# Long convolution and rational MLP in three stages: ScalarE issues the first stage's stores, x and v get three buffers, and the MLP weights are loaded later

## The edit

In the first stage x and v get three buffers, and SyncE's program only loads, in block order. ScalarE issues the stores of `bent`: the first half of a block after its third plus copy, the second half at the start of the next block, and each of the last block's four pairs by itself. Each store waits for the copies of both engines. The five loads of the last stage's constants and weights move from after the second stage's block 1 to after its last `bin_s` load, and the weights' buffers are made only after the first stage's buffers are released, so that they can share space with them.

```diff
+            XV_SLOTS = 3
-            x_s = sb("x_s", [ROWS, SLOTS, SIDES, BATCH, JB, D])
-            v_s = sb("v_s", [ROWS, SLOTS, SIDES, BATCH, JB, D])
+            x_s = sb("x_s", [ROWS, XV_SLOTS, SIDES, BATCH, JB, D])
+            v_s = sb("v_s", [ROWS, XV_SLOTS, SIDES, BATCH, JB, D])
...
                 def load_xv(b):
-                    s = b % SLOTS
+                    s = b % XV_SLOTS
                     for side, j in ((0, HALF_J + b * JB), (1, HALF_J - (b + 1) * JB)):
-                        if b >= SLOTS:
-                            sp.wait_ge(prod_done, (b - SLOTS) * SIDES + side + 1)
+                        if b >= XV_SLOTS:
+                            sp.wait_ge(prod_done, (b - XV_SLOTS) * SIDES + side + 1)
...
-                load_pos(1)
-                load_xv(1)
-                for b in range(-LEAD_MAKE, FOLDS):
-                    if inside(b):
-                        store(b, 0)
-                    if inside(b + LEAD_LOAD):
-                        load_pos(b + LEAD_LOAD)
-                        load_xv(b + LEAD_LOAD)
-                    if inside(b):
-                        store(b, 1)
+                for b in range(1, FOLDS):
+                    load_pos(b)
+                    load_xv(b)
...
             def _(act):
+                def store(b, half):
+                    s, at = b % SLOTS, half * HALF
+                    act.wait_ge(plus_out, b * JB + at + HALF)
+                    act.wait_ge(minus_out, b * JB + at + HALF)
+                    nc.scalar.dma_start(bent_halves[:, :, b * JB + at:b * JB + at + HALF, :],
+                                 bent_s[:, s, :, at:at + HALF].rearrange("p h i c f -> p h i (c f)")
+                                 ).then_inc(bent_out[s * 2 + half], 16)
+
+                def store_pair(b, i):
+                    n = b * JB + i
+                    act.wait_ge(plus_out, n + 1)
+                    act.wait_ge(minus_out, n + 1)
+                    nc.scalar.dma_start(bent_halves[:, :, n, :], bent_s[:, b % SLOTS, :, i].rearrange("p h c f -> p h (c f)")
+                                        ).then_inc(last_bent, 16)
...
                     if make:
                         posT_copy(b + LEAD_MAKE)
+                    if inside(b - 1):
+                        store(b - 1, 1)
                     if now:
                         plus_copy(b, 0)
                     if make:
                         relu(b + LEAD_MAKE)
                     if now:
-                        for i in range(1, JB):
-                            plus_copy(b, i)
+                        plus_copy(b, 1)
+                        if b == FOLDS - 1:
+                            store_pair(b, 0)
+                        plus_copy(b, 2)
+                        if b == FOLDS - 1:
+                            store_pair(b, 1)
+                        else:
+                            store(b, 0)
+                        plus_copy(b, 3)
+                for i in range(2, JB):
+                    store_pair(FOLDS - 1, i)
...
                 load_merged(1)
                 load_bin(1)
-                for dst, src in ((coef, ...), (den_raw, ...), (unfold_s, tab["unfold"]), (w_in_s, w_in), (w_out_s, ...)):
-                    sp.dma_start(dst[:], src).then_inc(later_in, 16)
                 AHEAD = SLOTS + 1
                 load_merged(2)
                 load_bin(2)
                 for blk in range(K_BLOCKS - 1):
                     if blk + AHEAD < K_BLOCKS:
                         load_merged(blk + AHEAD)
                         load_bin(blk + AHEAD)
+                    if blk + AHEAD == K_BLOCKS:
+                        for dst, src in ((coef, ...), (den_raw, ...), (unfold_s, tab["unfold"]), (w_in_s, w_in), (w_out_s, ...)):
+                            sp.dma_start(dst[:], src).then_inc(later_in, 16)
                     store(blk)
```

More of the change, by code:

```diff
@@ L107, in hyena_mlp @@
         turn_j = kept("turn_j", [J, K1, 3])
-        w_in_s, w_out_s = kept("w_in_s", [D, FF]), kept("w_out_s", [128, FT, D])
-        w_hi, w_lo = kept("w_hi", [D, FF], F32R), kept("w_lo", [D, FF], F32R)
         coef = kept("coef", [128, 4])
@@ L139, in hyena_mlp @@
             pos_in = sems("pos_in")
-            xv_in = [sems("xv_in_a"), sems("xv_in_b")]
-            bent_out = sems("bent_out", SLOTS * 2)
+            xv_in = [sems("xv_in_a", XV_SLOTS), sems("xv_in_b", XV_SLOTS)]
+            bent_out, last_bent = sems("bent_out", SLOTS * 2), sem("last_bent")
             pad_zero, prod_done, filt_done, sums_done = sem("pad_zero"), sem("prod_done"), sem("filt_done"), sem("sums_done")
@@ L148, in hyena_mlp @@
             HALF = JB // 2
-            LEAD_LOAD, LEAD_MAKE = 4, 2
+            LEAD_MAKE = 2
             PADS = 4 + 3 * SLOTS
@@ L205, in _ @@
                     for half in range(2):
-                        sp.wait_ge(bent_out[s * 2 + half], 16 * len(range(s, FOLDS, SLOTS)))
+                        sp.wait_ge(bent_out[s * 2 + half], 16 * len(range(s, FOLDS - 1, SLOTS)))
+                sp.wait_ge(last_bent, 16 * JB)
             @block.gpsimd
@@ L271, in product_a @@
                 def product_a(b):
-                    s = b % SLOTS
-                    dve.wait_ge(xv_in[0][s], 32 * (b // SLOTS + 1))
+                    s, xs = b % SLOTS, b % XV_SLOTS
+                    dve.wait_ge(xv_in[0][xs], 32 * (b // XV_SLOTS + 1))
                     if b >= SLOTS:
                         dve.wait_ge(sums_done, (b - SLOTS + 1) * 4)
-                    nc.vector.tensor_tensor(by_pairs(u_a, s), x_s[:, s, 0], v_s[:, s, 0], ALU.mult).then_inc(prod_done, 1)
+                    nc.vector.tensor_tensor(by_pairs(u_a, s), x_s[:, xs, 0], v_s[:, xs, 0], ALU.mult).then_inc(prod_done, 1)
                 def product_b(b, half):
-                    s = b % SLOTS
+                    s, xs = b % SLOTS, b % XV_SLOTS
                     if half == 0:
-                        dve.wait_ge(xv_in[1][s], 32 * (b // SLOTS + 1))
+                        dve.wait_ge(xv_in[1][xs], 32 * (b // XV_SLOTS + 1))
                     for i in range(half * HALF, (half + 1) * HALF):
@@ L284, in product_b @@
                         mul = nc.vector.tensor_tensor(u_b[:, s, i, 0:BD].rearrange("p (b d) -> p b d", b=BATCH),
-                                                      x_s[:, s, 1, :, j], v_s[:, s, 1, :, j], ALU.mult)
+                                                      x_s[:, xs, 1, :, j], v_s[:, xs, 1, :, j], ALU.mult)
                     if half == 1:
@@ L388, in _ @@
                             fold_pair(b, i, 1)
+        w_in_s, w_out_s = kept("w_in_s", [D, FF]), kept("w_out_s", [128, FT, D])
+        w_hi, w_lo = kept("w_hi", [D, FF], F32R), kept("w_lo", [D, FF], F32R)
         with ExitStack() as ctx:
@@ L463, in _ @@
                         load_bin(blk + AHEAD)
+                    if blk + AHEAD == K_BLOCKS:
+                        for dst, src in ((coef, a.rearrange("(o n) -> o n", o=1).to_broadcast([128, 4])),
+                                         (den_raw, b.rearrange("(o n) -> o n", o=1).to_broadcast([128, 2])),
+                                         (unfold_s, tab["unfold"]), (w_in_s, w_in),
+                                         (w_out_s, w_out.rearrange("(t p) d -> p t d", p=128))):
+                            sp.dma_start(dst[:], src).then_inc(later_in, 16)
                     store(blk)
```

## The computation

```python
h_filt = (np.maximum(pos_emb @ w1, 0.0) @ w2) * np.exp(-0.01 * pos)[:, None]
u = x * v                                       # x, v: (2, 12480, 128)
Uf = np.fft.rfft(u, n=2 * S, axis=1)
Hf = np.fft.rfft(h_filt, n=2 * S, axis=0)
y = np.fft.irfft(Uf * Hf[None], n=2 * S, axis=1)[:, :S]
t = (x * y).reshape(B * S, D)
h = t @ w_in                                    # w_in: (128, 2048)
P = a[0] + a[1] * h + a[2] * h**2 + a[3] * h**3
Q = 1.0 + abs(b[0]) * abs(h) + abs(b[1]) * h**2
out = (P / (Q + 1e-6)) @ w_out                  # w_out: (2048, 128)
```

## Baseline

| What | Value |
|---|---|
| Time, median of 3 runs | 2024.31 us (2021.98 to 2026.19) |
| Profiled execution, own time | 2027.77 us |
| Its span in the profile | 2026.0 us |
| Share of the span busy: TensorE, VectorE, ScalarE, GpSimd | 94%, 86%, 81%, 86% |
| First stage ends (next stage's first load is issued) | 255.06 us |
| Second stage ends (next stage's first load is issued) | 541.59 us |
| `bent` stores: KB each, count, us to landing | 1152.0, 30, 11.8 |

### One profiled run, no edit

The page is one execution under the profiler, slowest core; times in us unless marked ns, Lnnn a source line. Parts: engine busy times, 40 slices in busy tenths (PEclk is TensorE's granted clock), DMA queues, the critical chain, the costliest instruction groups (busy, mean ns, idle before and its releaser), DMA issues. The chain is left out here.

```text
span 2026.0 us, 27067 instructions
## 1 busy us (share of the span) xinstructions
PE 1913.1 (94%) x7898; PEld 1303.3 (64%) x7898; DVE 1737.4 (86%) x2375; ACT 1643.5 (81%) x2424; POOL 1733.6 (86%) x1226
## 2 busy tenths in 40 slices
PE   6989769999899999999999999999999999999997
PEld 4545447777666666666666666666666666666664
DVE  3745359999689999999999999999999999999997
ACT  1322235555489999999999999999999999999998
POOL 4644247777499999999999999999999999999997
PEclk9999989999999999999999999999999999999999
DMA  7888889999701111111111111111111111111100
GB/s 191 272 254 266 288 201 245 254 252 245 189 12 33 33 37 33 33 33 33 34 41 46 38 34 33 33 33 33 33 33 33 33 33 33 33 33 33 38 9 13
DMA packets 77101, 181.83 MB, mean 90 GB/s; under 512 B 15533, under 2 KB 19525, under 8 KB 74069
## 3 DMA queue, kind: packets, MB, share of 16 engines
q1 hardware_dynamic: 76957, 180.14, 32.7%
HBM read 108.36 MB, written 71.76 MB: 89 GB/s over the span
## 5 line engine op out<-in xcount | busy, mean ns | idle before, releaser
L711 POOL TENSOR_TENSOR den<-slope,mag 128x832 f32<-128x832 f32 x480 | 948.1, 1975 | 0.0
L947 PE MATMUL acc_p<-g_s,w_out_k 128*128 128x416 f32 x1920 | 767.4, 522 | 42.4 <-DVE g_s L864 22.0
L831 DVE SCALAR_TENSOR_TENSOR num<-square,level,h_p 128x832 f32<-128x832 f32 x480 | 518.0, 1079 | 83.7 <-ACT square L742 41.6
L703 POOL TENSOR_SCALAR slope<-mag,den_c 128x832 f32<-128x832 f32 x480 | 499.8, 1041 | 59.0 <-DVE mag L826 41.7
L864 DVE SCALAR_TENSOR_TENSOR g_s<-num,ratio,r_p 128x832 f32<-128x832 f32 x480 | 518.1, 1079 | 11.3 <-ACT r_p L758 4.6
L947 PEld LDWEIGHTS acc_p<-g_s,w_out_k 128*128 128x128 f32 x1920 | 341.2, 189 | 289.5 <-issue 183.3
L742 ACT ACTIVATE square<-h_p,centre 128x832 f32<-128x832 f32 x480 | 470.1, 979 | 37.4 <-DVE mag L826 35.1
L936 PE MATMUL h_p<-xy_hi,w_lo 128*128 128x416 f32 x960 | 456.0, 475 | 5.0 <-DVE num L831 3.5
L751 ACT ACTIVATE den<-den 128x832 f32<-128x832 f32 x480 | 442.5, 922 | 1.6 <-POOL den L711 1.5
L758 ACT ACTIVATE r_p<-den 128x832 f32<-128x832 f32 x480 | 428.4, 892 | 0.9 <-DVE g_s L864 0.7
L936 PE MATMUL h_p<-xy_lo,w_hi 128*128 128x416 f32 x960 | 337.2, 351 | 0.0
(11 more groups left out here) (79 smaller groups left out, 2191.9 us busy)
## 6 DMA issues: line engine op xcount, KB each, us to landing
bent<-bent_s SPq DMA_DIRECT2D x30, 1152.0 KB, 11.8
bin_s<-bent SPq DMA_DIRECT2D x23, 1440.0 KB, 10.5
x_s<-in_x SPq DMA_DIRECT2D x59, 416.0 KB
vin_s<-back SPq DMA_DIRECT2D x29, 768.0 KB, 5.8
back<-back_s SPq DMA_DIRECT2D x23, 960.0 KB, 12.3
v_s<-in_v SPq DMA_DIRECT2D x30, 416.0 KB
out<-o_s SPq DMA_DIRECT2D x60, 208.0 KB
merged_s<-table_merged SPq DMA_DIRECT2D x24, 225.0 KB, 3.8
```

The lines of the kernel that those rows point to most:

```text
L703: nc.gpsimd.tensor_scalar(slope[:, q % DEEP], mag[:, q % DEEP], den_c[:, 1:2], den_c[:, 0:1], ALU.mult, ALU.add).then_inc(slope_done, 1)
L711: nc.gpsimd.tensor_tensor(den[:, q % DEEP], slope[:, q % DEEP], mag[:, q % DEEP], ALU.mult).then_inc(den_done, 1)
L831: nc.vector.scalar_tensor_tensor(out=num[:, q % NUMS], in0=square[:, q % SQUARES], scalar=level[:], in1=h_p[:, q % 2, :, 0:TOK], op0=ALU.a ...
L947: mm = nc.tensor.matmul(acc_p[:, 0:TOK], w_out_k[:, ft], g_s[:, q % DEEP, t], start=(ft == 0), stop=(ft == FT - 1))
```

## A guess before measuring

The prediction took the first stage to be bounded by loads and products taking turns, leaving TensorE idle. Its terms summed as 2024.3 - 13 - 3 - 6 = 2002 us, between 1988 and 2016, with nothing moving in the third stage.

## On the chip

The kernel now needs 0.52% less time.

The changed kernel takes 2014.25 us (median of 6 runs, 2010.63 to 2015.76) against 2024.34 us of the kernel before on the same chip. The ratio is 0.9948 with a 95% interval of 0.9936 to 0.9960: faster by 0.52%, 10.5 us.

A forecast was written before the change was run, and what follows sets the result against it.

The forecast's parts named there:

- loads and products take turns; a third buffer lets loads run ahead: First stage: x and v loads wait for products to free one of two buffers; third buffer and moved stores save 13 us.
- The bound by TensorE's idle time: First stage: TensorE's idle rate, 9.3 us in 80, over some 190 us gives 22 us to win; 13 us taken.
- The bound by the DMA share: First stage: DMA share can rise from 0.86 to 0.94, or 8%, so 16 us to win.
- The weights: Second stage's start: moving the weights' loads gives back most of TensorE's 8.7 us wait for bin_s, 6 us.
- The pairs: First stage's end: storing the last block in pairs shortens a gap of about 14 us by 3 us.
- The rival, that ScalarE as issuer stalls TensorE: First stage: ScalarE frees PSUM late, TensorE stalls about 1 us per block, late weights delay stores; about 2030 us; slower 0.07.

## Looking back

### Why the prediction was right in direction and twice too large in size

The prediction was 2002 us, by four terms: 13 us from loads that run ahead, with a third buffer for x and v and stores that no longer stand in SyncE's queue, 3 us from storing the last block in pairs, 6 us from moving the weights, nothing from the third stage. Measured: 2014.25 us, ratio 0.9948 (0.9936 to 0.9960), 10.5 us in place of 22.

**What the measured 10.5 us are.** Moving the weights' loads alone took off 5.3 us (ratio 0.9974, 0.9961 to 0.9986). Moving the stores to ScalarE alone took off 3.8 us (0.9981, 0.9967 to 0.9994). The third buffer alone took off nothing (1.0006, 0.9993 to 1.0019), and taking it out of the changed kernel left 2013.51 us. Without the pairs the changed kernel took 2014.51 us (0.9957), so they are worth 1.8 us, not resolved. 5.3, 3.8 and 1.8 make 10.9.

**The step that failed: "loads and products take turns; a third buffer lets loads run ahead", 13 us.** It measured 3.8 us, all of it from the stores. The step rested on reading SyncE's 11.9 us at an x load, at 197.1 us, as a wait for the product that frees a buffer. That product, of the block two earlier, is this one in the kernel before:

```profile
183.71 1.36 DVE L276 TENSOR_TENSOR u_a<-x_s,v_s 104x1024 f32<-104x1024 f32 x1 [5.99 <-DMA v_s<-in_v]
```

It ended at 185.1 us, 12 us before the load came to its issue: the buffer was free. In the changed kernel an x load stood 12.4 us though its product had ended 22 us before. The load queue, and not the buffer, held them.

The main cause of the shortfall is that one load in front of them runs on few DMA engines, and the change left it as it was. Each block loads 87 rows of position data in 348 packets of 256 B. At the load's end 3.8 such packets were under way, where a load of 104 rows has 13.7 to 14.0; an estimate from these counts, with one packet per engine or a little more, is three engines for the 87 rows. What stands behind them in the load queue waits. In 19.5 of 140 us nothing but position packets moved for the loads (20.7 before), in 12 of them beside a store. Cutting this load into 80 and 7 rows made the changed kernel 13 us faster (1996.98 us, ratio to the kernel before 0.9882 where the change has 0.9948), with TensorE busy 40.0 of 40 us. Cutting it into 44 and 43 rows made it 19 us slower (2029.80 us, ratio 1.0040), with 1.3 packets under way at the end of the 43 rows. The bytes, the packets and the number of loads are the same in both cuts, so none of these explains the 32 us between them: the row counts of the parts do. That they act by the number of engines is read from the packets under way, since the trace does not name the engine of a packet.

The kernel before could have told. In its timeline the second block's x load, which waits for no semaphore at all, stood 7.6 us:

```profile
8.85 0.42 SPq L166 DMA_DIRECT2D pos_s<-in_pos_emb  x1
9.31 7.64 SPq L175 DMA_DIRECT2D x_s<-in_x  x1
```

A load with no wait that takes 7.6 us where others take 0.4 stands in front of a queue that takes no more, and the load in front of it is the position load.

**The bound by TensorE's idle time came out near by luck.** Idle time of 9.3 in 80 us, taken over 190 us, gave 22 us to win in the first stage's loop. The stores' 3.8 us and the cut's 13 us make 17 of them. But the idle rate of 140 to 220 us does not hold over the loop: from 60 to 100 us TensorE had no gap, and from 60 us to its last matmul of the stage (at 245.4 us) it idled 14.0 us. The rest went with its clock. TensorE's 810 matmuls of the stage were busy 214.7 us in the kernel before, at a granted clock of 0.91 to 0.96 from 100 to 220 us, and 204.2 us in the changed kernel with the 80 + 7 cut, which had no gap from 60 us on and 1.00 up to 220 us. These are single profiled executions, an early one of the kernel with the cut among them. The bound said about what was there to win; that the change would win 13 of it did not follow from it.

**The bound by the DMA share was misread.** The prediction took the mean share's way from 0.86 to 0.94 as 16 us to win, and 0.94 as full. The share is a mean over engines that carried different loads: the x and v loads, of 104 rows, had 13.7 to 14.0 packets under way, the 87 position rows 3.8 at their end. With the position load cut into 80 and 7 rows the share was 0.95 at 323 to 336 GB/s, where the kernel before moved 251 to 273; with the x and v loads cut as well it read up to 1.03.

**The weights: right.** 6 us forecast, 5.3 measured by moving them alone (2.8 to 7.9 us by the interval). The mechanism is the one named: the merged load behind the weights stood 8.0 us before and 0.33 after, and TensorE's later waits for `bin_s` fell from 8.7 to 3.3 us.

**The pairs: right in kind, perhaps smaller.** 3 us forecast; TensorE's wait at the second stage's start was 14.2 us before, 10.3 with the pairs and 12.0 in the changed kernel without them, and the timed runs give 1.8 us, with intervals that overlap.

**The rival, that ScalarE as issuer stalls TensorE and the time rises to 2030 us, did not come about.** With the stores on ScalarE alone the kernel was 3.8 us faster, and with the cut TensorE ran without a gap while ScalarE issued all the stores.

### What to carry to other kernels

When a load stands long at its issue, look up whether its semaphore had been reached. If it had, as here by 12 and 22 us, more buffers won't help, and the load in front is to be looked at. Check how widely each load is spread over the DMA engines; here its row count decided it. 87 rows in one load cost the changed kernel 13 us and the kernel before 18 us, and a cut into 80 and 7 got it back, while one into 44 and 43 made it worse. The mean DMA share, 0.82 to 0.91 here beside a stalled load queue, did not show this uneven spread, and its highest value in a profile was no ceiling. And a rate read in one stretch (9.3 us idle in 80) should be checked in the others before it is taken over the whole stage.

### What the runs showed of the hardware that was not expected

A load of 87 rows ran with 3.8 packets of 256 B under way at its end, one with 43 rows with 1.3, and one of 104 rows of 2 KB with 13.7 to 14.0. These stand nearly as 3, 1 and 13, the largest divisors of the row counts up to 16, and not as the row counts. While stores of 6 KB packets were under way in another queue, 256 B and 6 KB packets started in nearly equal number, 43 and 51, 51 and 53 per us, where without the stores up to 362 small ones started in a us: small packets in one queue are slowed by large ones in another. The 2 KB packets of x and v are slowed too: 101 of them started at 115 us, with no new store packet, and 43 at 117 us, beside 55 of 6 KB.
